# A search for a threshold, interleaved with matmuls: digits to the base 8 in place of base 4

**Profile.** One profiled execution on the slowest core, in us unless ns is written; L12 is line 12 of the kernel. 1 busy time (PEld: TensorE's weight loads), 2 busy tenths in 40 slices (PEclk: granted clock), 3 DMA queues, 4 the chain that ended last, 5 costly groups with the idle time before them and its releaser, 6 DMA issues.

```text
span 1040.6 us, 17046 instructions
## 1 busy us (share of the span) xinstructions
PE 1008.1 (97%) x6145; PEld 901.2 (87%) x6145; DVE 731.1 (70%) x2509; ACT 517.8 (50%) x1052; POOL 158.3 (15%) x146
## 2 busy tenths in 40 slices
PE   8999888899999999999999999999999999999997
PEld 7999744788889888988898889988998899989996
DVE  2899978777788778877887789678967643454321
ACT  1465645435453546354635453545354545463543
POOL 3799902000110001000200010001100110011001
PEclk9999989999999999999999999999999999999999
DMA  9888624510241014201430133013301241033000
GB/s 355 300 291 273 221 85 144 187 41 1 81 145 60 1 64 142 79 1 61 132 92 1 61 118 105 1 61 97 128 1 61 93 153 39 1 111 113 1 1 31
DMA packets 30276, 102.31 MB, mean 98 GB/s; under 512 B 3952, under 2 KB 4080, under 8 KB 30064
## 3 DMA queue, kind: packets, MB, share of 16 engines
q1 hardware_dynamic: 26352, 88.63, 25.7%
q0 software_dynamic: 3840, 12.59, 3.6%
HBM read 88.62 MB, written 12.58 MB: 97 GB/s over the span
## 4 chain that ended last, share of the span: by engine, by line
PE 75%; DVE 11%; POOL 7%; ACT 2%; issue 2%; DMA 2%; SPq 0%; POOLq 0%; DVEq 0%
PE psum L708 24%; PE psum L710 23%; PE psum L709 23%; POOL product L1278 4%; DVE tally L1002 2%; DVE hits L998 2%; POOL kdec L1268 1%; DVE wa_lo L1190 1%; DVE wb_lo L1193 1%; POOL qdec L1264 1%; PE psum L574 1%; PE psum L643 1%; DMA gate_rows<-gate 1%; PE psum L632 1%; ACT wa_hi L862 1%
## 5 line engine op out<-in xcount | busy, mean ns | idle before, releaser
L1210 DVE SCALAR_TENSOR_TENSOR soft<-psum,soft 128x384 f32<-128x384 f32 x128 | 71.2, 556 | 130.6 <-ACT soft L891 130.3
L708 PE MATMUL psum<-mT_hi,kept 128*128 128x384 f32 x416 | 145.6, 350 | 1.5 <-DVE soft L1210 1.5
L710 PE MATMUL psum<-mT_hi,kept 128*128 128x384 f32 x416 | 140.0, 337 | 0.0
L709 PE MATMUL psum<-mT_lo,kept 128*128 128x384 f32 x416 | 139.9, 336 | 0.0
L887 ACT ACTIVATE soft<-psum 128x384 f32<-128x384 f32 x128 | 62.8, 491 | 133.8 <-PE psum L710 133.2
L710 PE MATMUL psum<-kept,a_lo 128*128 128x512 f32 x312 | 123.6, 396 | 0.0
L709 PE MATMUL psum<-kept,a_hi 128*128 128x512 f32 x312 | 123.2, 395 | 0.0
L708 PE MATMUL psum<-kept,a_hi 128*128 128x512 f32 x312 | 121.3, 389 | 0.0
L1291 POOL DMA_INDIRECT rows_io<-x_rows,tok x24 | 25.2, 1050 | 584.9 <-DVE tok L1176 580.0
L897 ACT CAST a_hi<-soft 128x384 fp32r<-128x384 f32 x128 | 65.7, 513 | 92.8 <-DVE soft L1210 92.8
L708 PE MATMUL psum<-a_hi,wb_hi 128*128 128x384 f32 x256 | 87.7, 343 | 1.7 <-DVE a_lo L1199 1.7
(11 more groups left out here) (159 smaller groups left out, 2267.8 us busy)
## 6 DMA issues: line engine op xcount, KB each, us to landing
w_raw<-w_expert SPq DMA_DIRECT2D x64, 512.0 KB, 3.7
chunk<-qkv SPq DMA_DIRECT2D x48, 512.0 KB, 6.0
w_raw<-w_mlp SPq DMA_DIRECT2D x37, 512.0 KB, 3.5
x_rows<-row SPq DMA_DIRECT2D x24, 256.0 KB, 2.8
gate_cols<-gate_c SPq DMA_DIRECT2D x1, 2048.0 KB, 16.6
qtab<-c_qtab SPq DMA_DIRECT2D x5, 256.0 KB, 9.9
mask<-c_mask SPq DMA_DIRECT2D x1, 512.0 KB, 5.4
rows_io<-x_rows,tok POOLq DMA_INDIRECT x24, 3.5
```

Of the source, the lines that this page charges most:

```text
L708: e.matmul(o, lh, rh, start=start, stop=False, skip_group_check=True)
L709: e.matmul(o, lh, rl, start=False, stop=False, skip_group_check=True)
L710: return e.matmul(o, ll, rh, start=False, stop=stop, skip_group_check=True)
L1210: e.scalar_tensor_tensor(out=q, in0=psum[:, work_bank(("step", s)), 0:CAP], scalar=0.0, in1=q, op0=ALU.max, op1=ALU.add).then_inc(soft_don ...
```

**Timings so far.**

| | us |
|---|---|
| median of 3 runs (1042.82 to 1048.59) | 1044.62 |
| the profiled execution | 1042.53 |
| its span | 1040.6 |
| TensorE matmul busy | 1008.1 (97%) |
| VectorE busy | 731.1 (70%) |
| ScalarE busy | 517.8 (50%) |
| GpSimd busy | 158.3 (15%) |

**Computes.**

```python
x = attention(q, k, v)                       # 3072 tokens x 512
logits = x @ w_gate                          # 3072 x 8 experts
order, cap = np.argsort(-logits.flatten()), N // E      # cap = 384
for idx in order:                            # greedy, best score first
    tok, e = int(idx) // E, int(idx) % E
    if assigned[tok] >= 0 or counts[e] >= cap:
        continue
    assigned[tok] = e
    counts[e] += 1
for e in range(E):                           # 512 -> 1024 -> 512
    out[assigned == e] = np.maximum(x[assigned == e] @ w1[e], 0.0) @ w2[e]
h = out @ w_in                               # 512 -> 2048 -> 512 for all tokens
out = (np.maximum(h, 0.0) + np.log1p(np.exp(-np.abs(h)))) @ w_out
```

**Change tried.** The searches of rounds 1 to 6 take six digits of 3, 3, 3, 3, 2 and 2 bits in place of eight of 2 bits: four digits have 7 candidates and two have 3. Round 0 keeps its eight digits. `hits`, grown from 3 to 7 candidates, and `one_lane` become views of one tile, since they are used at different times. The plan with its slots is as before; the search ends four slots earlier in it.

```diff
+def digits(alone):
+    widths = [2] * 8 if alone else [3, 3, 3, 3, 2, 2]
+    out, place, at = [], 16, 0 if alone else 24
+    for width in widths:
+        place -= width
+        out.append((2 ** width - 1, 2.0 ** place, at))
+        at += 2 ** width - 1
+    return out
...
-        hits = sbuf(ctx, "hits", [P, 3, E, NT], BF16)
-        tally = sbuf(ctx, "tally", [P, 3 * E], BF16)
+        tally = sbuf(ctx, "tally", [P, 7 * E], BF16)
...
-        one_lane = sbuf(ctx, "one_lane", [P, NT, P], BF16)
+        bits_of = sbuf(ctx, "bits_of", [P, NT * P], BF16)
+        one_lane = bits_of[:].rearrange("p (t l) -> p t l", t=NT)
+        hits = bits_of[:, 0:7 * E * NT].rearrange("p (j e t) -> p j e t", j=7, e=E)
...
-                        count_named(3 * E)
+                        count_named(n * E)
...
-                for i in range(8):
-                    w.wait_ge(*last[0])
-                    for j in range(3):
-                        hit = raises(e.tensor_scalar(hits[:, j], key[:], steps[:, j:j + 1] if i == 0 else cand[:, j:j + 1],
+                listed = digits(alone)
+                for i, (n, place, at_n) in enumerate(listed):
+                    w.wait_ge(*last[0])
+                    for j in range(n):
+                        hit = raises(e.tensor_scalar(hits[:, j], key[:],
+                                                     steps[:, at_n + j:at_n + j + 1] if i == 0 else cand[:, j:j + 1],
                                                      None, ALU.is_ge), hits_made)
                     if not alone:
                         w.wait_ge(*hit)
-                        raises(e.tensor_reduce(tally[:], hits[:].rearrange("p j e t -> p (j e) t"), AX, ALU.add), tally_made)
+                        raises(e.tensor_reduce(tally[:, 0:n * E], hits[:, 0:n].rearrange("p j e t -> p (j e) t"), AX, ALU.add),
+                               tally_made)
...
-                    link(e.tensor_reduce(top[:, 0:3], counts.rearrange("p (j e) -> p j e", j=3), AX, ALU.max))
+                    link(e.tensor_reduce(top[:, 0:n], counts.rearrange("p (j e) -> p j e", j=n), AX, ALU.max))
...
```

More of the change, by code:

```diff
@@ L52, in tables @@
         "prefer": np.broadcast_to(np.arange(E, 0, -1.0), (P, E)),
-        "steps": np.broadcast_to(np.outer(4.0 ** np.arange(7, -1, -1), [1, 2, 3]).ravel(), (P, 24)),
+        "steps": np.broadcast_to([j * place for alone in (True, False) for n, place, _ in digits(alone)
+                                  for j in range(1, n + 1)], (P, 58)),
         "where": np.stack([np.broadcast_to(i[:, None], (P, n_tile)),
@@ L284, in build @@
         keys = sbuf(ctx, "keys", [P, 4, NT])
-        cand = sbuf(ctx, "cand", [P, 3])
-        base = sbuf(ctx, "base", [P, 3])
+        cand = sbuf(ctx, "cand", [P, 7])
+        base = sbuf(ctx, "base", [P, 7])
         thr = sbuf(ctx, "thr", [P, 4])
-        top = sbuf(ctx, "top", [P, 4])
+        top = sbuf(ctx, "top", [P, 8])
         closed = sbuf(ctx, "closed", [P, E])
@@ L636, in search_sums @@
             def search_sums(alone):
-                for i in range(8):
+                for n, _, _ in digits(alone):
                     if alone:
-                        for j in range(3):
+                        for j in range(n):
                             made["hits"] += 1
@@ L1001, in search @@
                         w.wait_ge(*hit)
-                        raises(e.tensor_reduce(tally[:], hits[:].rearrange("p j e t -> p (j e) t"), AX, ALU.add), tally_made)
-                    if i < 7:
+                        raises(e.tensor_reduce(tally[:, 0:n * E], hits[:, 0:n].rearrange("p j e t -> p (j e) t"), AX, ALU.add),
+                               tally_made)
+                    if i + 1 < len(listed):
+                        n_next, _, at_next = listed[i + 1]
                         w.wait_ge(*thr_set)
-                        e.tensor_scalar(base[:], steps[:, 3 * i + 3:3 * i + 6], thr[:, 0:1], None, ALU.add)
+                        e.tensor_scalar(base[:, 0:n_next], steps[:, at_next:at_next + n_next], thr[:, 0:1], None, ALU.add)
                     yield
@@ L1014, in search @@
                     else:
-                        counts = psum[:, ROUTE_BANK, 0:3 * E]
+                        counts = psum[:, ROUTE_BANK, 0:n * E]
                         yield
@@ L1018, in search @@
                         w.wait_ge(tally_summed, sums["tally"])
-                    link(e.tensor_reduce(top[:, 0:3], counts.rearrange("p (j e) -> p j e", j=3), AX, ALU.max))
+                    link(e.tensor_reduce(top[:, 0:n], counts.rearrange("p (j e) -> p j e", j=n), AX, ALU.max))
                     w.wait_ge(*last[0])
-                    link(e.tensor_scalar(top[:, 0:3], top[:, 0:3], float(CAP), None, ALU.is_ge, ALU.add,
+                    link(e.tensor_scalar(top[:, 0:n], top[:, 0:n], float(CAP), None, ALU.is_ge, ALU.add,
                                          accum_out=thr[:, 1:2]))
                     w.wait_ge(*last[0])
[L1024 to L1027, removed]
+                    if i + 1 < len(listed):
+                        link(e.scalar_tensor_tensor(out=cand[:, 0:n_next], in0=thr[:, 1:2].to_broadcast([P, n_next]), scalar=place,
+                                                    in1=base[:, 0:n_next], op0=ALU.mult, op1=ALU.add))
+                        thr_set = raises(e.scalar_tensor_tensor(out=thr[:, 0:1], in0=thr[:, 1:2], scalar=place,
                                                                 in1=thr[:, 0:1], op0=ALU.mult, op1=ALU.add), route_step)
                     else:
-                        link(e.scalar_tensor_tensor(out=thr[:, 0:1], in0=thr[:, 1:2], scalar=4.0 ** (7 - i),
+                        link(e.scalar_tensor_tensor(out=thr[:, 0:1], in0=thr[:, 1:2], scalar=place,
                                                     in1=thr[:, 0:1], op0=ALU.mult, op1=ALU.add))
@@ L1100, in route @@
                     w.wait_ge(*last[0])
-                link(e.tensor_reduce(top[:, 3:4], chosen[:], AX, ALU.max))
+                link(e.tensor_reduce(top[:, 7:8], chosen[:], AX, ALU.max))
                 w.wait_ge(*last[0])
-                link(e.tensor_scalar(chosen[:], chosen[:], top[:, 3:4], None, ALU.is_equal))
+                link(e.tensor_scalar(chosen[:], chosen[:], top[:, 7:8], None, ALU.is_equal))
                 if r >= 2:
                     w.wait_ge(expert_taken, r - 1)
-                raises(e.tensor_scalar(expert[:, r % 2:r % 2 + 1], top[:, 3:4], -1.0, float(E), ALU.mult, ALU.add),
+                raises(e.tensor_scalar(expert[:, r % 2:r % 2 + 1], top[:, 7:8], -1.0, float(E), ALU.mult, ALU.add),
                        expert_named)
```

**Outcome.** Run time went up by 9.2%.

The changed kernel takes 1139.57 us (median of 4 runs, 1137.43 to 1144.03) where the kernel before takes 1044.21 us: a ratio of 1.0918 with a 95% interval of 1.0884 to 1.0952, 95 us slower.

The account below looks back on a forecast made before the run. The prediction took TensorE to set the end, with VectorE level in the expert's steps. Waits of 38 us over six rounds, less 4.5 us of saved counts, made about 34 us more: 1078 us, between 1055 and 1098 us.

Parts of the forecast that it names:

- The bound: Whole kernel: TensorE sets the end almost everywhere; in an expert's steps VectorE is as full, 14.31 of 15 us busy.
- the price of a wide digit: On VectorE: 0.84 us for four more comparisons and 0.80 us for the longer reduce, so 1.64 us longer.
- the way to a faster kernel: Buffers' lead keeps VectorE's backlog from TensorE, VectorE catches up in the MLP's steps: about 1040 us; faster by over 0.5%, chance 0.06.
- The forecast for the expert's steps: Six wide digits a round add 9.8 us to VectorE; some 6.4 us is left for TensorE to wait, 38 us over six rounds.
- 1.4 us that VectorE has free: Expert's steps: about 0.7 us free in 15 us of windows, taken as 1.4 us in the roughly 30 us stage.
- 2 us of lead: Expert's steps: an estimated 2 us by which VectorE may fall behind before TensorE must wait.
- 38 us, less 4.5 us, about 34 us more: Whole kernel: 38 us of waits in the expert's steps over six rounds, less 4.5 us for removed counts, giving 1078 us.
- The clock: TensorE's clock over the whole kernel: the prediction's sum had no term for it.
- The MLP's steps: Stage where VectorE was said to have time to spare; the sum held no cost for it.
- The end of the routing: The search's end in the plan: the prediction's sum had no term for its move.
- The gain of 24 fewer counts: On TensorE: four counts a round removed, 24 in all, at 186 ns each, saving at most 4.5 us.

**Why the prediction was right in direction and far too small.**

The main cause of the 95 us is the work that the wide digits add to VectorE. A digit with 7 candidates holds it 1.6 us longer than one with 3 (0.80 us of comparisons, and a reduce of 1553 instead of 753 ns). With all that follows the search put back to its old place, wide digits alone cost 67.7 us, and narrow ones 1.5 us (in a kernel that leaves the last four bits of each half of the key out of the search). Most of it falls where VectorE was already full: in an expert's steps it was busy for 14.31 of 15 us before the change, and TensorE, which takes each digit's count in program order, waits there for VectorE 38.1 us longer than before, more than half of the 68.6 us of waits that the change adds. When the same extra work was taken out of the digits and put behind other work of VectorE, TensorE waited there no less (51.5 us more than before), so in that stage it is the load and not the longer chain from count to count that makes the loss of the change.

The second cause is a side effect: with 12 digits in a plan made for 16, the search ended four slots earlier, and TensorE came to the matmuls that turn one-lane masks and slots' values into a token list 2.5 us before VectorE had made both. That alone, with narrow digits, cost 24 us.

The bound was read rightly: that TensorE sets the end, that VectorE is level with it in the expert's steps, and that TensorE would wait at the counts. So was the price of a wide digit, 1.64 us forecast. That a tally could be late without TensorE noticing, the way to a faster kernel, did not come about.

The forecast for the expert's steps, six wide digits of 1.64 us less 1.4 us that VectorE has free and 2 us of lead, 6.4 us a round and 38 us in six, came out as well: 6.5 us of waits in the round from 556 to 606 us, where there had been 0.3 us, and 38.1 us more in all. Part of that is luck, since the 2 us of lead had no row behind it. The 1.4 us were scaled up from 15 us; before the change VectorE had 1.7 us free in the 24 us where the stage's digits lie, and 2.9 us in the 6 us behind them. The third line is the MLP's steps that follow:

```profile
517.00:541.00 24.00, 23.68 (x137) 22.66 (x137) 22.29 (x82) 9.48 (x18) 2.20 (x3) 1.00 0.42 130
541.00:547.00 6.00, 6.00 (x37) 6.00 (x36) 3.15 (x7) 1.94 (x4) 0.00 (x0) 1.00 0.01 3
547.00:613.00 66.00, 65.70 (x361) 57.93 (x360) 48.96 (x184) 36.45 (x72) 3.15 (x3) 1.00 0.14 45
```

The step that failed is the rest of the sum, "38 us, less 4.5 us, about 34 us more": it held nothing but these 38 us and a gain. Three terms stood at nothing that cost 56 us, and the gain did not show.

- The clock was held constant. After waits TensorE ran stretches at half its clock; by the records of the granted clock that cost 25.9 us in the changed kernel.
- The MLP's steps were priced at nothing, since VectorE has idle time there (it was busy for 74% of such a stage before). But two of a round's eight wide digits stand there. Each is a block of 3.0 us in VectorE's order, and behind these blocks TensorE waited 15.3 us longer for tallies and for `soft`, a step of VectorE that frees a bank which TensorE needs. With narrow digits these waits did not rise at all.
- The end of the routing, four slots earlier, was priced at nothing for the same reason. The plan gave TensorE its slots' matmuls one slot behind the masks, and the shift put them into the same slot: 16.0 us of waits where there had been 0.8 us. Moved alone, with narrow digits, it cost 24 us, clock included.
- The gain of 24 fewer counts, at most 4.5 us, did not show: with 12 narrow digits and the end put back the kernel took 1044.82 us against 1043.35 us.

Three things stay open. The clock's part is read from the records of the granted clock and was not isolated by a run. Why the extra work apart from the digits cost more waits in the expert's steps than the wide digits themselves (51.5 against 34.5 us) is not shown; it is only in part that a piece of it takes longer, 1.75 against 1.64 us. And with four empty slots put inside the searches the kernel still took 35 us more than before. Its trace puts half of the waits that are left, 15.4 us, into the MLP's steps, and 14.8 us into the expert's steps, where four wide digits and two empty slots in place of six wide ones should have left about 5 us. The longest of these waits in a round, VectorE's lines first:

```profile
541.66 0.69 DVE L1212 TENSOR_TENSOR wa_lo<-w_raw,wa_hi 128x512 fp32r<-128x512 f32 x1 [1.12 <-ACT wa_hi L878]
544.90 1.55 DVE L1020 TENSOR_REDUCE tally<-bits_of 128x56 bf16<-128x1344 bf16 x1
...
546.51 0.20 PE L671 MATMUL psum<-tally,ones 128*128 128x56 bf16 x1 [1.71 <-DVE tally L1020]
```

VectorE had stood idle for 1.12 us, waiting for ScalarE's part of a split that stands ahead of the wide digit, and then made TensorE wait for 1.71 us. So with less load the order of the work matters in the expert's steps too; by how much, no run tells.

**What to carry to other kernels.**

Fewer rounds of a search pay only if the engine that makes the comparisons has time: base 8 has 34 comparisons a search where base 4 had 24, and here they fell into the stage where VectorE was 95% busy, while its mean of 70% hid it. Read the stage, and grant a lead only with a row that shows one. Idle time in a stage does not make work free there either: a block of 3.0 us ahead of a 0.55 us step held TensorE up for 1.8 us in a stage where VectorE was busy for three quarters of the time. So ask what stands behind a longer block, too. A plan that places the work of two engines by slot number is tuned to the number of slots: whoever shortens one chain should put empty slots where the old ones were, and look again at every wait behind it. To waits of TensorE add the clock: in the changed kernel each 1 us of waiting went with about another 0.4 us (25.9/68.6).

**What the runs showed of the hardware.**

A short hole can be enough to bring the clock down. After the hole of 2.5 us TensorE ran at half clock for some 3.4 us (the 1.7 us lost, at half speed): there its matmuls over 384 columns start 320 ns apart (642.11 and 642.43 us), against 172 ns at full clock. It does not follow each hole: TensorE was busy for 0.03 us between 568 and 570 us, and the granted clock stayed at 1.00 through the 16 us around it, but after a wait of 2.1 us that ended at 589.07 us it was 0.50 from 590 to 592 us. The Trainium skill, "TensorE: Matmul & The Clock Gate", "Part 1: The HAM clock gate (the "warmup" mystery)", names two levels, 1.2 and 2.4 GHz, and the trace agrees with the two spacings.

The reduce of bf16 hits over 24 tiles costs the same per element at every width: 353, 753, 953 and 1553 ns for 192, 576, 768 and 1344 elements a partition, 1.04 ns for each further one. The Trainium skill, "VectorE: DVE Perf Modes", section "🔬 The perf-mode tier table (the rule you actually need)", lists `tensor_reduce` with the basic rate for all types, and the trace agrees.
